# Attention values: the last keys of two heads in one 64x128 TensorE tile, after all first keys

**Profile.** The page is one execution under the profiler, slowest core; times in us unless marked ns, Lnnn a source line. Parts: engine busy times, 40 slices in busy tenths (PEclk is TensorE's granted clock), DMA queues, the critical chain, the costliest instruction groups (busy, mean ns, idle before and its releaser), DMA issues.

```text
span 1716.8 us, 27407 instructions
## 1 busy us (share of the span) xinstructions
PE 1691.8 (99%) x9698; PEld 1380.9 (80%) x9698; DVE 1161.3 (68%) x1981; ACT 886.5 (52%) x2079; POOL 118.6 (7%) x151
## 2 busy tenths in 40 slices
PE   6899999999999999999999999999999999999999
PEld 5678787888878788888888888888888888888887
DVE  6787666666666666665688676766666767676665
ACT  6676666666666666664666343434343434333333
POOL 3301202021120200000000000000000000000000
PEclk8899999999999999999999999999999999999999
DMA  7523113131221312020233010000000010101000
GB/s 200 163 83 105 53 47 109 50 92 34 90 66 46 108 43 61 20 83 1 73 99 106 17 40 10 34 16 25 24 17 32 6 42 0 49 0 49 0 25 25
DMA packets 91803, 92.03 MB, mean 54 GB/s; under 512 B 9824, under 2 KB 61024, under 8 KB 91744
## 3 DMA queue, kind: packets, MB, share of 16 engines
q1 hardware_dynamic: 85696, 86.53, 16.5%
q10 hardware_dynamic: 6048, 4.72, 0.9%
HBM read 63.96 MB, written 27.26 MB: 53 GB/s over the span
## 4 chain that ended last, share of the span: by engine, by line
PE 97%; DVE 1%; DMA 1%; ACT 1%; issue 0%; SPq 0%
PE h_ps L559 46%; PE y_ps L575 46%; PE unit_ps L627 2%; PE unit_ps L601 1%; PE unit_ps L610 1%; DMA v_first<-v 1%; DMA y_stage<-w_out 0%; ACT fourth L745 0%; ACT arena L745 0%; DVE v_main L966 0%; DVE g_lo L856 0%; DVE arena L921 0%; DVE temps L869 0%; ACT arena L752 0%; DVE fourth L924 0%
## 5 line engine op out<-in xcount | busy, mean ns | idle before, releaser
L559 PE MATMUL h_ps<-x_hi,w_in_hi 128*128 128x512 f32 x1152 | 458.2, 398 | 1.4 <-DVE x_lo L929 1.4
L559 PE MATMUL h_ps<-x_lo,w_in_hi 128*128 128x512 f32 x1152 | 450.4, 391 | 0.0
L559 PE MATMUL h_ps<-x_hi,w_in_lo 128*128 128x512 f32 x1152 | 450.2, 391 | 0.0
L559 PEld LDWEIGHTS h_ps<-x_hi,w_in_hi 128*128 128x128 f32 x1152 | 217.0, 188 | 50.4 <-issue 5.0
L559 PEld LDWEIGHTS h_ps<-x_hi,w_in_lo 128*128 128x128 f32 x1152 | 216.9, 188 | 46.5
L559 PEld LDWEIGHTS h_ps<-x_lo,w_in_hi 128*128 128x128 f32 x1152 | 217.1, 188 | 43.0
L729 ACT ACTIVATE temps<-temps 128x512 f32<-128x512 f32 x144 | 91.2, 633 | 286.1 <-DVE temps L894 286.1
L866 DVE TENSOR_TENSOR temps<-temps,h_ps 128x512 f32<-128x512 f32 x144 | 99.1, 688 | 201.4 <-ACT temps L715 201.1
L575 PE MATMUL y_ps<-g_hi,w_out_hi 128*128 128x512 f32 x576 | 230.4, 400 | 0.3 <-DVE g_lo L856 0.3
L575 PE MATMUL y_ps<-g_lo,w_out_hi 128*128 128x512 f32 x576 | 226.4, 393 | 0.0
L575 PE MATMUL y_ps<-g_hi,w_out_lo 128*128 128x512 f32 x576 | 225.3, 391 | 0.0
(11 more groups left out here) (130 smaller groups left out, 2135.5 us busy)
## 6 DMA issues: line engine op xcount, KB each, us to landing
arena<-q_t SPq DMA_DIRECT2D x38, 256.0 KB, 3.3
y_t<-y_stage SPq DMA_DIRECT2D x36, 256.0 KB, 2.3
x_raw<-y_t SPq DMA_DIRECT2D x36, 256.0 KB, 3.8
out<-y_stage SPq DMA_DIRECT2D x36, 256.0 KB, 2.1
arena<-k_t SPq DMA_DIRECT2D x15, 576.0 KB, 3.9
x_raw<-x_t SPq DMA_DIRECT2D x32, 256.0 KB, 3.7
arena<-v SPq DMA_DIRECT2D x28, 256.0 KB, 3.9
x_t<-arena SPq DMA_DIRECT2D x28, 256.0 KB, 2.4
```

Of the source, the lines that this page charges most:

```text
L559: last = pe.matmul(h_ps[:, c % 2, :], w[:, c, k, :], x[:, k, :], start=(k == 0 and i == 0), stop=(k == KB - 1 and i == 2))
```

**Old kernel.**

- time, median of 3: 1717.44 us (1716.8 to 1717.7)
- profiled execution, its own time: 1718.59 us
- its span in the profile: 1716.8 us
- mean granted TensorE clock: 0.991 of full
- TensorE matmuls (PE) busy: 1691.8 us, 99% of the span
- VectorE (DVE), ScalarE (ACT) busy: 68%, 52%
- DMA, mean over the span: 54 GB/s

**Reference program.**

```python
# q, k, v: batch 8, 8 heads, 576 positions, head dim 64; keys and values pooled by 8 -> 72 keys
k_p = k.reshape(B, H, 72, 8, D).mean(axis=3)
v_p = v.reshape(B, H, 72, 8, D).mean(axis=3)
attn = softmax(q @ k_p.T / sqrt(D))
x = attn @ v_p                         # -> 4608 tokens x 512
h = x @ w_in1;  x = (h - tanh(h)) @ w_out1     # d_ff 2048
h = x @ w_in2;  out = (h * cos(h)) @ w_out2
```

**Patch.** In `values`, the 16 matmuls of a unit (8 with `v_main`, 8 with `v_rest`) become 12. All 8 with `v_main` come first, 64x64 tiles as before, in another order; then 4 with `v_rest`, each of 64 rows by 128 columns, which holds the rests of two neighbouring heads and adds to the sums of both. The flags that begin a sum are set for the first two heads of a half only. What is computed stays the same.

```diff
-                for lo in (0, HALF):
-                    for w, block in ((v_main, None), (v_rest, SIDE)):
-                        for a in range(2):
-                            rows = slice(a * MAIN, (a + 1) * MAIN)
-                            for i in range(lo, lo + HALF):
-                                at = a * 512 + i // 2 * n
-                                last = pe.matmul(att_ps[s][i % 2 * DH:(i % 2 + 1) * DH, at:at + n], w[rows, i, :],
-                                                 probs_t[s][rows, i if block is None else block, P - n:P],
-                                                 start=block is None, stop=block is not None)
+                for i in range(SIDE):
+                    for a in range(2):
+                        rows, at = slice(a * MAIN, (a + 1) * MAIN), a * 512 + i // 2 * n
+                        pe.matmul(att_ps[s][i % 2 * DH:(i % 2 + 1) * DH, at:at + n], v_main[rows, i, :],
+                                  probs_t[s][rows, i, P - n:P], start=i < 2, stop=False, skip_group_check=True)
+                for j in range(HALF):
+                    for a in range(2):
+                        rows, at = slice(a * MAIN, (a + 1) * MAIN), a * 512 + j * n
+                        last = pe.matmul(att_ps[s][:, at:at + n], v_rest[rows, 2 * j:2 * j + 2, :].rearrange("p i d -> p (i d)"),
+                                         probs_t[s][rows, SIDE, P - n:P], start=False, stop=True,
+                                         skip_group_check=True)
                 last.then_inc(pv_done, 1)
```

**Forecast.** TensorE was taken to set the end, with the values on its path. A tile-shape change in each of some 37 units, 37 x 0.2 = 7 us on about 1717 us, gave a forecast of 1723 us, between 1710 and 1727.

**After the run.** Change in run time: +0.50%.

| | before | after |
|---|---|---|
| median | 1717.70 us (1716.8 to 1718.5, 5 runs) | 1726.42 us (1724.5 to 1727.1, 5 runs) |
| ratio to before | | 1.0050, 95% interval 1.0035 to 1.0064 |
| span of the profiled execution | 1716.8 us | 1722.7 us |

The change makes the kernel 8.7 us slower. The profiled execution of after is its fastest one (1724.5 us).

The account below looks back on a forecast made before the run.

Parts of the forecast that it names:

- fewer matmuls save nothing: Values step: streaming columns bounds it, not issuing instructions; four wide rests need the array as long as eight narrow, about 0.40 us.
- The strongest way to the other side: Values step: wide rests cost no more per record, rests halve to 0.20 us, shape change hidden; 1710 us; faster given 0.26.
- The same for 64 positions: Values steps of 64 positions (0.63 us): counted like those of 128 among the 37 units, 0.2 us lost each.
- the added term: Middle of each values step: the change from 64x64 to 64x128 tiles costs 0.2 us, 37 x 0.2 = 7 us.
- the fixed part of the whole step: Values step: about 0.23 us that does not depend on columns, read as the cost of entering small tiles.

**Why the prediction was right, and where it was off.**

**The main cause: one more change of TensorE's tile shape in each step of the values.** The forecast was a slower kernel: in some 37 steps a change from 64x64 tiles to 64x128 ones, at 0.2 us each, 1723 us. (37 x 0.2 us on top of 1717.4 us make 1724.8 us; the forecast stands a little below its own sum.) It measured 1726.42 us against 1717.70 us, 8.7 us slower, near the upper end of the stated range. With the rests (the last 8 keys of each head) put back into 64x64 tiles, in the new order and place, the kernel took 1717.31 us against 1716.39 us of the kernel before on the same chip, 1.0004 of it (0.9994 to 1.0014). With the same small and wide matmuls in turns, so that the shape changed three times in a step and not once, it took 1739.06 us, and a step of 128 positions 1.60 us where the change has 1.25 us: 0.35 us for two changes of shape. The Trainium skill ("TensorEngine Tiling (Array Packing)", Key Properties) states that a change of tiling mode drains TensorE. These runs agree in that 64x64 to 64x128 has a price, though the rows stay halved: 0.16 to 0.18 us a change, on average of the way in and the way out. That it is a drain no view shows.

**That fewer matmuls save nothing: right for 128 positions.** The reasoning was that a wide tile (64 rows by 128 columns, the rests of two heads) fills two quarters of the array, so four wide rests need as long as eight narrow ones (64x64). With the four wide matmuls issued a second time, the second set took 0.44 us; the eight narrow ones, without a change of shape, took 0.44 us. The strongest way to the other side, wide rests at half price and a hidden change of shape (1710 us), fell with both numbers.

**The same for 64 positions: wrong.** The forecast went on to treat a unit of 64 positions like one of 128: four wide rests as long as eight narrow ones, plus the change of shape. Eight narrow rests of 64 columns take 0.23 us, the second set of wide ones 0.45 us: a wide record takes some 55 ns whether 128 or 64 columns stream. When the wide tile used 96 of its 128 weight columns, the piece of the wide rests fell from 0.59 to 0.48 us, with the streamed columns unchanged, and a weight load from 188 to 160 ns: the floor goes with the weight load. 0.11 us over 8 records is 14 ns a record, half of the 28 ns that each load is shorter, which fits two halves of the rows that load side by side. The Trainium skill ("TensorE: Matmul & The Clock Gate", LDWEIGHTS) gives a load's time in ns as its number of columns over 1.2, by an estimate from that 27 ns for 32 columns. The difference between the load records agrees with it; the whole record is longer than the page's 107 ns for 128 columns. So a 64-position step lost 0.34 us net and not 0.2 us, 7 x 0.14 = 1 us that the sum lacked. The change of shape has only 0.14 us of it (0.59 - 0.45), the floor 0.22 us (0.45 - 0.23).

**The size of the added term: right, with a small return that was not seen.** The price of the change of shape was put at 0.2 us, from the fixed part of the whole step (0.23 us) and from the layer matmuls behind it (2.99 against 2.72 us). In the wide piece of 128 positions it measured 0.65 - 0.44 = 0.21 us. In return the 12 layer matmuls behind the step took 2.95 us and not 2.99 us, 0.04 us less than before. It is not the shape alone that makes this cheaper: behind narrow tiles of 64 positions they took 2.95 us as well. What does make it cheaper was not tried.

**The whole sum.** 28 steps at 0.18 us and 7 at 0.34 us give 7.4 us, inside the measured 6.0 to 11.0 us (0.35% to 0.64% of 1717.7). By its parts this is 28 x 0.21 + 7 x 0.14 = 6.9 us for the change of shape, 7 x 0.22 = 1.5 us for the floor and 1.2 us in return, 7.2 us with rounding. That the forecast's 37 x 0.2 us comes to the same is partly luck: it counted two steps that lie in the start, and left out the floor and the return, which nearly cancel. Between the same two points of the first layer the two traces differ by 6.8 us. Some 0.8 us more came behind the last step (from 5.0 to 5.8 us by the last matmuls); what made them was not separated.

**What to carry to other kernels.**

Count changes of tile shape as well as matmuls: a step that merges small matmuls into a wider tile buys no array time if the wide tile fills as many quarters, and pays for each change of shape in the stream (here 0.14 to 0.21 us). A step that is on TensorE's own path should stay in one shape from end to end. Before tiles are widened for short moving operands, see whether the weight load, which grows with the tile's columns, takes longer than the streaming that is to hide it.

**What was not expected of the hardware.**

A wide record (64 rows by 128 weight columns, float32) took 55 ns with 128 streamed columns and 56 ns with 64 (0.44 and 0.45 us for eight), while narrow ones (64 by 64) took 27 and 14 ns (16 in 0.44 and 0.23 us). The load of a tile took 133 ns with 64 weight columns, 160 ns with 96 and 188 ns with 128, some 27 ns for every 32 columns. The 12 layer matmuls behind a step of tiles took 2.99 us after narrow tiles with 128 columns, 2.95 us after narrow ones with 64 and 2.94 to 2.97 us after wide ones with either, and 2.72 us where no shape changed.
